# The first expert of a mixture starts on two tiles of tokens instead of one

### What is the reference?

```python
# q, k, v: (2, 8, 768, 64); 1536 tokens of width 512 after the attention
scores = (q @ k.T) / sqrt(64); keep = is_sink | in_window
a = softmax(where(keep, scores, -1e9)); x = a @ v        # -> x: (1536, 512)
# first mixture: w1 (4, 512, 1024), w2 (4, 1024, 512)
p = domain_probs / domain_probs.sum(-1)
for e in range(4):
    out += p[:, e:e + 1] * (relu(x @ w1[e]) @ w2[e])
# second mixture: w1 (8, 512, 1024), w2 (8, 1024, 512)
idx = argmax(cosine(out, expert_emb) / tau); gate = softmax(...)[idx]
for e in range(8):
    y[idx == e] = gate * (relu(out[idx == e] @ w1[e]) @ w2[e])
```

### What was edited?

The three tiles of the first chunk come to the first expert in two uses: before, tile 0 and then tiles 1 and 2; after, tiles 0 and 1 and then tile 2. So the plan finishes the attention of two tiles ahead of the first use. The second use has one tile and 8 down parts; the four w1 pieces of the next expert, which were split at every fourth of 16 parts, are split there at every second of 8.

```diff
@@ the uses
-            parts = [(0, 1), (1, CHUNKS[c] - 1)] if near and not uses else [(0, CHUNKS[c])]
+            parts = [(0, 2), (2, CHUNKS[c] - 2)] if near and not uses else [(0, CHUNKS[c])]
             uses += [(c, e, t, n) for t, n in parts]
@@ mixture_order(u)
-        assert not new_next or tiles * FT >= 4 * W1P - 2
+        apart = 4 if tiles > 1 else 2
+        assert not new_next or tiles * FT >= apart * W1P - 2
...
-                if new_next and at % 4 == 1 and at // 4 < W1P:
-                    yield ("split_w", load_of[u + 1], at // 4)
-                    yield ("split_w_lo", load_of[u + 1], at // 4)
+                if new_next and at % apart == 1 and at // apart < W1P:
+                    yield ("split_w", load_of[u + 1], at // apart)
+                    yield ("split_w_lo", load_of[u + 1], at // apart)
```

### What does the profiler show before the change?

How to read it: one execution, slowest core, us unless ns; L and a number is a source line. 1 busy time by engine, 2 the same in 40 slices (tenths; PEclk the granted TensorE clock), 3 DMA queues, 4 the chain that set the end, 5 groups by cost and what they waited for, 6 DMA issues and landing times. The chain is left out here.

```text
span 854.6 us, 12912 instructions
## 1 busy us (share of the span) xinstructions
PE 827.8 (97%) x4527; PEld 740.9 (87%) x4527; DVE 544.0 (64%) x1115; ACT 416.5 (49%) x795; POOL 212.3 (25%) x252
## 2 busy tenths in 40 slices
PE   5889999999999999999999999999999999999997
PEld 4889999898989999898989999888898778888885
DVE  6674675743378786438777645885545775798443
ACT  5774675632346363334646321252345454687441
POOL 6774423411133242214232100001000222121210
PEclk9889999999999999999999999999999999999999
DMA  6444453532244352314434220434631597994400
GB/s 221 147 161 163 138 182 106 169 102 80 74 137 152 120 195 73 103 51 146 137 99 141 94 75 29 144 123 151 248 120 38 188 372 264 385 344 146 143 34 30
DMA packets 51583, 124.40 MB, mean 146 GB/s; under 512 B 5207, under 2 KB 5223, under 8 KB 51376
## 3 DMA queue, kind: packets, MB, share of 16 engines
q1 hardware_dynamic: 47200, 112.90, 38.8%
q0 software_dynamic: 2576, 7.39, 2.4%
q10 hardware_dynamic: 1728, 3.15, 1.0%
HBM read 117.12 MB, written 7.08 MB: 145 GB/s over the span
## 5 line engine op out<-in xcount | busy, mean ns | idle before, releaser
L1626 PE MATMUL bank<-xTh,w1h 128*128 128x384 f32 (+2 forms) x544 | 180.5, 332 | 3.5 <-DVE xTl L1370 2.0
L1628 PE MATMUL bank<-xTh,w1l 128*128 128x384 f32 (+2 forms) x544 | 179.0, 329 | 0.0
L1627 PE MATMUL bank<-xTl,w1h 128*128 128x384 f32 (+2 forms) x544 | 178.9, 329 | 0.0
L1063 ACT ACTIVATE hTh<-bank 128x384 fp32r<-128x384 f32 (+2 forms) x136 | 64.2, 473 | 183.9 <-PE bank L1628 183.7
L1626 PE MATMUL bank<-w2h,hTh 128*128 128x512 f32 x384 | 152.9, 398 | 0.0
L1628 PE MATMUL bank<-w2h,hTl 128*128 128x512 f32 x384 | 150.7, 392 | 0.0
L1627 PE MATMUL bank<-w2l,hTh 128*128 128x512 f32 x384 | 150.2, 391 | 0.0
L1384 DVE SCALAR_TENSOR_TENSOR hTl<-bank,hTh 128x384 fp32r<-128x384 f32 (+2 forms) x136 | 72.0, 531 | 86.9 <-ACT hTh L1063 86.3
L1626 PEld LDWEIGHTS bank<-xTh,w1h 128*128 128x128 f32 x544 | 102.6, 189 | 5.1 <-DVE xTl L1370 2.7
L1627 PEld LDWEIGHTS bank<-xTl,w1h 128*128 128x128 f32 x544 | 102.7, 189 | 0.6
L1628 PEld LDWEIGHTS bank<-xTh,w1l 128*128 128x128 f32 x544 | 102.6, 189 | 0.0
(11 more groups left out here) (236 smaller groups left out, 1526.1 us busy)
## 6 DMA issues: line engine op xcount, KB each, us to landing
ring_a<-w1a SPq DMA_DIRECT2D x52, 512.0 KB, 3.8
ring_a<-w2a SPq DMA_DIRECT2D x52, 512.0 KB, 4.1
ring_b<-w1b SPq DMA_DIRECT2D x28, 512.0 KB, 7.5
raw_qk<-qk SPq DMA_DIRECT2D x48, 256.0 KB, 3.5
ring_b_more<-w2b SPq DMA_DIRECT2D x24, 512.0 KB, 6.1
ring_b<-w2b SPq DMA_DIRECT2D x12, 512.0 KB, 5.7
ring_b_more<-w1b SPq DMA_DIRECT2D x8, 512.0 KB, 5.6
raw_v<-v SPq DMA_DIRECT2D x12, 256.0 KB, 2.7
```

The source lines that it names most:

```text
L1063: eng.activation(hTh[:, f, cols], moe_bank[moe_no["up", u, f] % 3][:, 0:cols.stop - cols.start], ACT.Relu).then_inc(h_hi, 1)
L1626: eng.matmul(o, ah, bh, start=start, stop=False)
L1627: eng.matmul(o, ah, bl, start=False, stop=False)
L1628: return eng.matmul(o, al, bh, start=False, stop=stop)
```

### How fast was the old version?

| | before |
|---|---|
| median of 3 runs | 855.71 us |
| profiled execution, own time | 856.37 us |
| its span in the profile | 854.6 us |
| TensorE (PE) busy | 827.8 us, 97% |
| VectorE (DVE) busy | 544.0 us, 64% |
| ScalarE (ACT) busy | 416.5 us, 49% |
| GpSimd (POOL) busy | 212.3 us, 25% |
| granted TensorE clock, mean | 0.991 |

### What was expected?

TensorE time lost before about 70 us, and any new hole after, was taken to count: 8.7 us against 7.2 (+1.5), plus about 2 for the hole, summed as +3 to +4, less up to 1: 858.4 us, range 855.0 to 862.5.

### What happened to the run time?

New time over old: 1.0034, so close to no change.

The changed kernel takes 857.98 us in the median of 7 runs (857.46 to 861.02), the kernel before 855.69 us (854.80 to 856.14). The ratio is 1.0034, interval [1.0021, 1.0047]: 2.3 us slower. Executions of one kernel differ by a few microseconds, and not by the clock alone (two of the changed kernel took 857.73 and 861.02 us, both with a mean granted clock of 0.995); those over 1.5% above the fastest of their kernel are left out of every comparison.

The account below looks back on a forecast made before the run.

Parts of the forecast that it names:

- the two places of the loss: The second tile's attention without a mixture, losing 6.7 us, and a hole ahead of the second expert, about 2 us.
- the hole at the second expert: Ahead of the second expert, TensorE waits for the fourth w1 piece: about 2 us, perhaps a slower clock behind.
- My chain of terms: Fourth w1 piece: load waits for first piece's split, lands 3.8 us later, split in 2.3: some 9.5 us after downs begin.
- Length and loss of the stretch: Second tile's attention with no mixture beside it: some 14.7 us, of which TensorE works 8 us and loses 6.7 us.
- GpSimd's pace: In the attention alone, GpSimd busy 3.7 us for each head pair, so four pairs take some 14.7 us.
- Two microseconds until the clock is back: The two-tile use behind the attention should run dense, apart from 2 us of slow clock at its start.
- The clock of the kernel before: Before, a granted clock of 0.83 in the second stretch costs about 3.5 us, part of 7.2 us lost.

### Why was the prediction right?

I had forecast 858.4 us (855.0 to 862.5), slower as the likeliest; the changed kernel took 857.98 us against 855.69 us. The direction and the two places of the loss held; the sizes of the terms were off, partly against each other, so that the number is nearer than its parts.

- **Main cause.** Before, the attention of the second and the third tile ran beside the one-tile use of the first expert. After, the second tile's attention runs with no mixture beside it, and the first use waits for its very last result: TensorE idles 5.47 of the 15.47 us between 31.5 and 46.97 us. From 31.5 us to the sixth accumulation its idle time rises from 3.75 to 6.41 us while the half clock costs 0.86 us less, and the sum is the 1.8 us by which the profiled kernel is late at that mark, which is the sixth time that VectorE adds up a tile's output. The changed kernel without TensorE's wait at the second expert (that expert's first weights split in their first 128 columns only, so with a wrong output) was still 1.5 us slower than before in the median (857.11 against 855.59 us, interval of the ratio 0.9990 to 1.0032, which includes no loss), and in its trace 1.0 us late. The kernel before, made to attend two tiles first and to wait for the second tile's x, was 1.0042 [1.0010, 1.0075] times as long as before; without its slowest execution the median is 1.7 us up. Without that wait, so that the first use started on the first tile while the second was being finished, no loss could be measured (0.9991 [0.9971, 1.0011]). So the last wait probably carries a good part of the loss; the intervals overlap, and this isn't shown. These experiments point the same way; none of them measures the price to better than a microsecond.
- **Second cause, the hole at the second expert.** The second use has one tile after the change, so the next expert's weights have half as long to be split, and TensorE waits for their last part. I had forecast such a wait and given it about 2 us. It measured 0.94 us of waiting, 1.28 us between two matmuls that stand 0.17 apart; without it the stretch behind the first use fell from 131.20 to 129.99 us. My chain of terms (first piece split, its buffer freed, fourth piece loaded, split) was the right one: with the four splits moved next to each other ScalarE waited 2.23 us for that load, and the hole stayed at 1.09 us. The chain's length was right as well, 9.7 us from the start of the downs to the last split against some 9.5; what was off is when TensorE wants the piece, 8.6 us after that start and not 7.5, since attention matmuls stand between the downs.
- **Length and loss of the stretch.** For the attention of the second tile alone I had forecast 14.7 us, by GpSimd's pace, and 6.7 us of it lost to TensorE. It took 15.47 us; the same matmuls keep TensorE busy 8.09 us at full clock in the kernel whose first use doesn't wait, so 7.4 us were lost, 5.47 idle and 1.9 to the half clock. The length is near, but not for the reason given: GpSimd was busy 12.67 us, 3.2 us a pair of heads where I had 3.7, and 1.47 us is the last wait, for the second tile's x. With the first use free of that wait it started at 44.51 us, 1.6 us before the second tile's x was there. Taking GpSimd's work for the second tile away ahead of the stretch made the kernel slower (863.19 against 856.23 us), as VectorE then held up TensorE. That GpSimd sets the pace is not shown.
- **Two microseconds until the clock is back.** I had added 2 us for a slow clock at the start of the two-tile use. This term failed: the two-tile use ran at a granted clock of 1.00 from its start. The clock fell inside the stretch instead. With filler work that kept it at 1.00 there, the second tile's x came 15.38 us after the first tile's in place of 16.40, so the slow clock cost about 1.0 us of time.
- **The clock of the kernel before.** I had counted 3.5 us of half clock there. By the traces it is 2.75 us behind 31.5 us, and 1.89 us after the change, so 0.86 us is given back. It makes the loss smaller, but the terms added up to +3 to +4 us where the medians show 2.3 us and the profiled pair 1.8 us at the sixth accumulation. About 1 us of the difference is the size of the second expert's hole; the rest is that stretch and clock together came to 0.9 us more than before (7.4 against 6.5 us lost) and not to 1.5.

### What carries over to other kernels?

Work that fills another stage's waits has to be there while that stage waits: starting with a larger block of the filler, later, leaves the slow producer alone for longer. Cost both what is uncovered and what the uncovered stretch's last handover adds, since a first step that needs everything waits for the very last result. And a shorter stage ahead of a weight change must still be as long as the chain "split, free the buffer, load, split"; if the load is the last link, moving the splits forward does nothing.

### What did the runs show of the hardware?

The same idle time didn't always cost the clock. Windows of the stretch without a mixture, in the kernel with two tiles attended first, and then those of the kernel that also waits for the second tile's x, there in the two stretches up to 80 us:

```profile
31.50:44.51 13.01, 8.09 (x57) 6.68 (x56) 9.40 (x33) 10.63 (x30) 11.12 (x15) 1.00 0.32 100
```

```profile
31.50:48.75 17.25, 10.45 (x56) 9.14 (x56) 12.26 (x41) 13.58 (x38) 13.22 (x17) 0.80 0.28 86
51.00:80.00 29.00, 29.00 (x133) 28.50 (x132) 13.53 (x37) 14.46 (x39) 9.70 (x13) 0.50 0.30 101
```

TensorE idled 4.92 of 13.01 us in the first with the clock at 1.00 (2.4 GHz), and 6.80 of 17.25 us in the second, where it fell. In the second the clock then stayed at 0.50 (1.2 GHz) for all of 29 us in which TensorE was busy without a gap, most of it with matmuls of 128 columns. I had expected a busy TensorE to get its clock back in a few microseconds, as it did in the kernel before, where it was at half speed from about 53.6 to 60.4 us after a wait of 2.00 us. Only one profile shows those 29 us. Seven of this kernel's twelve executions had a mean clock of 0.980 or below, and none of the 23 of the kernel before that were timed beside it; what held the clock down was not tested. The Trainium skill, "TensorE: Matmul & The Clock Gate", section "HAM oscillation — how this bites in real kernels", tells of a kernel whose waits between bursts of matmuls send the clock back to half each time. The trace of the kernel before agrees in kind, with one such wait and its 0.83 between 50 and 70.6 us; the 29 busy microseconds at half speed are not of that kind.

What such a stretch costs also depends on what it falls on: inside the attention alone the slow clock cost about 1.0 us by the comparison above, as much of it filled time in which TensorE would have waited. Beside dense matmuls it costs nearly half of its length: in the kernel before, matmuls of 256 columns start 0.12 us apart at full clock and 0.21 us apart at half.
